# Attention turns in a written-out order on every engine, with the two running sums as separate calls

### What does this kernel compute?

```python
def _attn_ref(q, k, v, a_re, a_im):              # (4, 8, 768, 48) each
    mag = np.sqrt(a_re * a_re + a_im * a_im)
    scale = np.minimum(mag, 0.999) / (mag + 1e-06)
    a_re_n, a_im_n = (a_re * scale, a_im * scale)
    for t in range(S):
        ar, ai = (a_re_n[:, :, t, :, None], a_im_n[:, :, t, :, None])
        new_re = ar * S_re - ai * S_im
        new_im = ar * S_im + ai * S_re
        S_re, S_im = (new_re + k_t outer v_t, new_im)
        y[:, :, t] = q_t @ S_re
# _moe_ref: x (3072, 384); argmax over 8 experts of x @ w_gate + bias;
#   out[mask] = gate * (relu(x[mask] @ w1[e]) @ w2[e]), F = 1024
# _moe2_ref: g = x @ w_gate; (g * sigmoid(g) * (x @ w_val)) @ w_out, F = 1536
```

### What does the change do?

No operation of the computation is added or left out, but for one more load of ScalarE's function table near the end of the attention. Four things change.

The list of calls of every engine is written out to the last turn in a new order, loops and all; also in the first 20 turns, where a list existed, calls change places. `cumulate` becomes `cumulate_ln` and `cumulate_angle`, with a semaphore each. The first wait on GpSimd's constants is for the two triangles (4 steps) in place of all 15 steps, and later users of the other constants wait for them on their own. The input loads are issued in a new order, the decays of the second chunk ahead of the first queries and keys.

```diff
-        c_lt = sem("cumulated_in_psum")
+        c_Lt = sem("cumulated_ln_in_psum")
+        c_lt = sem("cumulated_angle_in_psum")
+        POOL_TRIANGLES = 4
...
-            def cumulate(n, routed):
+            def cumulate_ln(n, routed):
                 m, b = divmod(n, B)
-                k = piece_of(n)
-                pe.wait_ge(c_L, k + 1)
+                if n == 0:
+                    pe.wait_ge(s_pc, POOL_TRIANGLES)
+                pe.wait_ge(c_L, piece_of(n) + 1)
+                after(pe, c_ex, n)
+                after(pe, c_rlc, routed)
+                nc.tensor.matmul(psum[:, 0, 0:DM], causal[:], la[:, m % 3, b], start=True, stop=True).then_inc(c_Lt, 1)
+
+            def cumulate_angle(n):
+                m, b = divmod(n, B)
+                if n == 0:
+                    pe.wait_ge(s_pc, POOL_TRIANGLES)
                 if m == 0:
-                    pe.wait_ge(c_th, k + 1)
+                    pe.wait_ge(c_th, piece_of(n) + 1)
                 else:
                     pe.wait_ge(c_car, m)
-                after(pe, c_ex, n)
-                after(pe, c_rlc, routed)
-                nc.tensor.matmul(psum[:, 0, 0:DM], causal[:], la[:, m % 3, b], start=True, stop=True)
                 after(pe, c_fr, n)
                 nc.tensor.matmul(psum[:, 1, 0:DM], cum_t[:], lb[:, m % 3, b], start=True, stop=True).then_inc(c_lt, 1)
...
             def decays(n):
-                act_e.wait_ge(c_lt, n + 1)
+                act_e.wait_ge(c_Lt, n + 1)
...
-            for u in range(TURN_0, UNITS + 3):
-                if u < UNITS:
-                    transpose(u)
-                if u % 2 == 0 and u >= 4:
-                    rows_and_logits((u - 4) // 2, add_before(u))
-                if 1 <= u <= UNITS:
-                    scores(u - 1)
...
+            cumulate_ln(13, 8)
+            scores(18)
+            transpose(20)
+            cumulate_ln(14, 8)
+            cumulate_angle(13)
+            scores(19)
+            kv(18)
+            y_transposed(18)
+            kv(19)
+            rows_and_logits(8, 15)
+            cumulate_angle(14)
+            y_transposed(19)
...
             load_a(0, 0, (0,))
             load_a(0, 1)
-            load_qk(0, 0)
             load_a(1, 0)
             load_a(1, 1)
+            load_qk(0, 0)
             load_qk(0, 1)
+            load_router()
+            load_v(0)
+            load_qk(0, 3)
             load_qk(0, 2)
+            load_qk(1, 0)
             keep_turns(0, 0)
...
             ln_exp_tables()
+            ln_re(0)
             square_im(0)
-            ln_re(0)
+            inverse_re(0)
+            square_im(1)
             ln_mag2(0)
-            inverse_re(0)
+            ln_re(1)
             inverse_mag(0)
+            inverse_re(1)
             correction(0)
             trig_tables()
             angle(0)
             ln_exp_tables()
-            ln_re(1)
-            square_im(1)
             decays(0)
...
+            trig(5, 0)
+            evacuate(37)
+            ln_exp_tables()
+            exp_batch(0)
...
+            evacuate(40)
+            trig_tables()
+            trig(5, 1)
```

More of the change, by code:

```diff
@@ L557, in _ @@
             move_state(7)
[L559 to L570, removed]
+            pool.wait_ge(c_prod, 12)
+            decay(15)
+            move_state(8)
+            move_state(9)
+            sorting_constants()
+            modality_bias_rows()
+            decay(16)
+            move_state(10)
+            move_state(11)
+            move_state(12)
+            pool.wait_ge(c_prod, 15)
+            decay(17)
+            move_state(13)
+            decay(18)
+            pool.wait_ge(c_prod, 16)
+            decay(19)
+            decay(20)
+            pool.wait_ge(c_prod, 19)
+            decay(21)
+            decay(22)
+            move_state(14)
+            move_state(15)
+            move_state(16)
+            move_state(17)
+            pool.wait_ge(c_prod, 20)
+            decay(23)
+            move_state(18)
+            move_state(19)
             scale_rows()
@@ L681, in _, with load_router @@
+            def load_router():
+                sp.wait_ge(s_pc, POOL_REC)
+                for half in range(2):
+                    sp.dma_start(mix[half * HALF:half * HALF + D, :, D2:MIX],
+                                 moe_w_gate.rearrange("(j f d) e -> f d j e", f=2, d=D)[half]).then_inc(c_mix, 16)
             load_a(0, 0, (0,))
             load_a(0, 1)
-            load_qk(0, 0)
             load_a(1, 0)
             load_a(1, 1)
+            load_qk(0, 0)
             load_qk(0, 1)
+            load_router()
@@ L687, in _ @@
+            load_v(0)
+            load_qk(0, 3)
             load_qk(0, 2)
+            load_qk(1, 0)
             keep_turns(0, 0)
-            load_qk(0, 3)
-            load_v(0)
-            load_qk(1, 0)
+            load_qk(1, 3)
+            load_a(2, 1)
             load_a(2, 0)
-            load_a(2, 1)
+            load_qk(1, 2)
             keep_turns(0, 1)
             spread_decay(0)
[L696 to L699, removed]
@@ new lines, in _ @@
+            load_qk(1, 1)
+            load_qk(2, 1)
+            load_a(3, 1)
+            load_v(1)
+            load_qk(2, 2)
+            load_a(3, 0)
+            keep_turns(1, 0)
+            keep_turns(1, 1)
+            spread_decay(1)
+            load_qk(2, 0)
+            load_router_inputs()
+            load_v(2)
+            load_qk(2, 3)
+            load_a(4, 1)
+            keep_turns(2, 0)
+            load_a(4, 0)
+            keep_turns(2, 1)
+            load_qk(3, 3)
+            load_qk(3, 2)
@@ new lines, in _ @@
+            load_qk(3, 1)
+            spread_decay(2)
+            load_qk(3, 0)
+            load_qk(4, 0)
+            keep_turns(3, 0)
+            keep_turns(3, 1)
+            load_v(3)
+            load_a(5, 0)
+            load_qk(4, 3)
+            load_a(5, 1)
+            spread_decay(3)
+            load_v(4)
+            load_qk(4, 1)
+            load_qk(5, 1)
+            keep_turns(4, 0)
+            spread_decay(4)
+            keep_turns(4, 1)
+            load_qk(5, 0)
+            load_qk(4, 2)
@@ L1149, in _ @@
             rotate(5)
+            mask(9)
+            fraction(8)
             lowest_re(4)
-            fraction(8)
-            add_kv(3)
-            highest_im(3)
[L1154 to L1159, removed]
+            add_kv(4)
+            rotate(6)
+            fraction(9)
+            mag2(4)
+            sum_logits(3)
+            mask(10)
+            rotate(7)
+            mask(11)
+            fraction(10)
@@ new lines, in _ @@
+            sum_logits(8)
+            ratio(5)
+            add_kv(9)
+            ln_a(5)
+            mask(20)
+            mask(21)
+            fraction(15)
+            add_kv(10)
+            sum_logits(9)
+            rotate(12)
+            mask(22)
+            sum_logits(10)
+            mask(23)
+            rotate(13)
+            mask(24)
+            add_carry(4)
+            add_kv(11)
+            fraction(16)
+            mask(25)
+            sum_logits(11)
+            lowest_re(6)
@@ new lines, in _ @@
+            rotate(14)
+            add_kv(12)
+            mask(26)
+            mag2(6)
+            mask(27)
+            fraction(17)
+            rotate(15)
+            sum_logits(12)
+            ratio(6)
+            add_kv(13)
+            fraction(18)
+            mask(28)
+            mask(29)
+            highest_im(5)
+            ln_a(6)
+            sum_logits(13)
+            add_kv(14)
+            fraction(19)
+            rotate(16)
+            mask(30)
+            mask(31)
@@ new lines, in _ @@
+            add_carry(5)
+            rotate(17)
+            add_kv(15)
+            sum_logits(14)
+            fraction(20)
+            rotate(18)
+            mask(32)
+            mask(33)
+            fraction(21)
+            add_kv(16)
+            sum_logits(15)
+            mask(34)
+            route_batch(0)
+            mask(35)
+            count_batch(0)
+            rotate(19)
+            fraction(22)
+            highest_im(6)
+            add_kv(17)
+            mask(36)
+            mask(37)
@@ new lines, in _ @@
+            sum_logits(16)
+            fraction(23)
+            rotate(20)
+            add_kv(18)
+            vote()
+            mask(38)
+            gate_batch(0)
+            mask(39)
+            rotate(21)
+            sum_logits(17)
+            rotate(22)
+            mask(40)
+            mask(41)
+            sum_logits(18)
+            add_kv(19)
+            mask(42)
+            sum_logits(19)
+            mask(43)
+            rotate(23)
+            mask(44)
+            mask(45)
@@ L1247, in _ @@
+            place_batch(0)
+            sum_logits(20)
+            sum_logits(21)
+            count_votes()
+            route_batch(1)
+            count_batch(1)
+            mask(46)
+            mask(47)
+            sum_logits(22)
+            gate_batch(1)
```

(306 more changed lines are left out.)

447 lines of the change are left out of this document (176 added, 271 removed).

### What did one profiled run look like?

How to read it: one execution, slowest core, us unless ns; L and a number is a source line. 1 busy time by engine, 2 the same in 40 slices (tenths; PEclk the granted TensorE clock), 3 DMA queues, 4 the chain that set the end, 5 groups by cost and what they waited for, 6 DMA issues and landing times.

```text
span 978.8 us, 15363 instructions
## 1 busy us (share of the span) xinstructions
PE 923.5 (94%) x6014; PEld 881.4 (90%) x6014; DVE 559.8 (57%) x960; ACT 373.0 (38%) x536; POOL 183.2 (19%) x207
## 2 busy tenths in 40 slices
PE   2799999999879999999999999999999999999996
PEld 0677978888769999999999999999999999999995
DVE  7998787755565666666644545444454544445442
ACT  7997998846443444444431111111111111111111
POOL 7246353533752111100000010100101010010101
PEclk9999999999979999999999999999999999999999
DMA  5554432120378977666601010100001010000000
GB/s 194 144 164 163 93 90 81 19 59 17 115 238 298 313 243 253 223 197 194 187 29 33 8 41 1 49 1 25 25 10 40 1 49 1 25 25 1 25 1 24
DMA packets 68661, 90.56 MB, mean 93 GB/s; under 512 B 26575, under 2 KB 55519, under 8 KB 68580
## 3 DMA queue, kind: packets, MB, share of 16 engines
q1 hardware_dynamic: 57444, 62.91, 21.4%
q0 software_dynamic: 4288, 14.18, 4.1%
q10 hardware_dynamic: 6848, 12.39, 3.7%
HBM read 69.72 MB, written 19.72 MB: 91 GB/s over the span
## 4 chain that ended last, share of the span: by engine, by line
PE 85%; ACT 6%; issue 3%; DVE 2%; POOL 2%; DMA 2%; SPq 0%; POOLq 0%; ACTq 0%; DVEq 0%
PE psum L2076 30%; PE psum L2088 15%; PE psum L2027 10%; PE psum L2040 10%; PE psum L1777 4%; PE psum L1786 4%; PE psum L1822 2%; PE psum L1767 2%; PE psum L1803 2%; PE psum L1825 2%; PE psum L1756 1%; PE psum L1758 1%; ACT L1375 1%; ACT arena L1453 1%; PE psum L1997 1%
## 5 line engine op out<-in xcount | busy, mean ns | idle before, releaser
L2076 PE MATMUL psum<-xT_parts,w_parts 128*128 128x384 f32 x1728 | 318.5, 337 | 1.8 <-issue 1.8
L2076 PEld LDWEIGHTS psum<-xT_parts,w_parts 128*128 128x128 f32 x1728 | 303.9, 188 | 2.1 <-issue 2.1
L1357 DVE TENSOR_TENSOR group_work<-group_work,psum 128x384 f32<-128x384 f32 x96 | 53.3, 555 | 235.0 <-ACT group_work L1734 235.0
L1734 ACT ACTIVATE group_work<-psum 128x384 f32<-128x384 f32 x96 | 47.1, 491 | 364.3 <-PE psum L2076 359.7
L2088 PE MATMUL psum<-w_parts,act_parts 128*128 128x384 f32 x864 | 168.0, 338 | 1.3 <-DVE act_parts L1364 1.2
L2088 PEld LDWEIGHTS psum<-w_parts,act_parts 128*128 128x128 f32 x864 | 152.4, 188 | 4.0 <-DVE act_parts L1364 4.0
L635 POOL DMA_INDIRECT out<-group_work,sorted_id x24 | 23.4, 976 | 535.6 <-ACT group_work L1741 530.7
L2027 PE MATMUL psum<-xT_parts,expert_parts 128*128 128x400 f32 x576 | 117.2, 348 | 1.9 <-DVE expert_parts L1299 1.6
L2040 PE MATMUL psum<-act_parts,expert_parts 128*128 128x400 f32 x576 | 114.8, 343 | 0.0
L2027 PEld LDWEIGHTS psum<-xT_parts,expert_parts 128*128 128x128 f32 x576 | 103.6, 188 | 2.4 <-DVE expert_parts L1299 1.7
L2040 PEld LDWEIGHTS psum<-act_parts,expert_parts 128*128 128x128 f32 x576 | 104.8, 188 | 0.2
(11 more groups left out here) (201 smaller groups left out, 1055.1 us busy)
## 6 DMA issues: line engine op xcount, KB each, us to landing
group_work<-in_w_pieces SPq DMA_DIRECT2D x64, 384.0 KB, 4.0
yT_scratch<-group_work ACTq DMA_DIRECT2D x8, 600.0 KB, 6.3
arena<-in_q_rows SPq DMA_DIRECT2D x24, 192.0 KB, 3.8
arena<-in_k_rows SPq DMA_DIRECT2D x24, 192.0 KB, 4.3
arena<-in_v_rows SPq DMA_DIRECT2D x24, 192.0 KB, 3.6
x_scratch<-x_all SPq DMA_DIRECT2D x24, 192.0 KB, 1.9
group_work<-yT_scratch SPq DMA_DIRECT2D x8, 576.0 KB, 3.8
xs_scratch<-group_work POOLq DMA_DIRECT2D x7, 576.0 KB, 5.4
```

The costliest lines, as they stand in the source:

```text
L1357: link(nc.vector.tensor_tensor(sig[:, w % 2, :], sig[:, w % 2, :], psum[:, w % 2, 0:GW], ALU.mult))
L2076: last = nc.tensor.matmul(psum[:, b, 0:GW], wt[:, i, k, f * P:(f + 1) * P], x_p[:, j, g % 2, k, 0:GW], start=(k == n == 0), stop=(k == KC ...
```

### How long did it take before?

| what | us |
|---|---|
| median of 3 runs (lowest to highest) | 978.32 (977.26 to 978.86) |
| profiled execution | 980.54 |
| its span in the trace | 978.8 |
| TensorE busy over the span | 923.5 (94%) |
| VectorE busy | 559.8 (57%) |
| ScalarE busy | 373.0 (38%) |
| GpSimd busy | 183.2 (19%) |

### What did the forecast say?

TensorE was taken to limit most of the attention, ScalarE and VectorE to set the pace in the first 100 us. Gains of 2 + 2 + 1.5 = 5.5 us off 978.3 gave 972.8 us, range 966.5 to 978.3.

### Did it help?

Faster: a run takes 1.3% less time than it did.

The kernel after takes 965.9 us (median of 4 runs, 963.56 to 966.63) against 978.4 us before (977.26 to 978.86): 12.5 us less, a ratio of 0.987 with a 95% interval of 0.985 to 0.9889.

What follows compares the result with a forecast made beforehand.

Steps and rivals of the forecast that it cites:

- TensorE is the limit and nothing takes work away: Attention: TensorE limits most of the way, busy 144.4 of 150 us from 100 to 250 us; its gain reaches the end almost whole.
- Of the 5.6 us idle from 100 to 250 us, 1.5 us will go: From 100 us on: 1.5 us won from TensorE's 5.6 us idle and the rows matmul's 5.9 us wait for ScalarE.
- at most 5.6 us: From 100 to 250 us: the most a better order could win, TensorE being busy 144.4 of 150 us.
- 4 us in the first 100 us: Start of the attention: 2 us won in the first 50 us and 2 us from 50 to 100 us.
- The low clock that the prediction named as a possible gain: From 50 to 100 us: clock at 0.93; perhaps less of it, within the 2 us expected there.
- ScalarE's idle time in the first 50 us: First 50 us: ScalarE's 6.7 us idle, with VectorE's 8.2 us, bounds what a new order gains; 2 us expected.
- The signals and the constants bring little: Start: TensorE's 12.9 us wait for GpSimd's constants goes, but the ln and exp chain takes most of that time anyway.
- moves rather than vanishes: Start: the 7.8 us wait for the second angle stays in another place, as the same unit's rotation needs that angle.
- A call that is ready stands behind one whose input comes late: Rival, mainly at first queries and keys: TensorE idles 5 us more in first 100 us, about 983 us; slower side 0.15.

### Why the prediction fell short

**The main cause.** The kernel became 12.5 us faster because the new order closes TensorE's waits for the other engines over the whole attention, in the start and in the steady turns alike; no engine has less work. Take ScalarE's copy of turn 47, the last turn, as the mark. In both traces TensorE has as many matmuls behind it there. Up to it the kernel before took 258.4 us with TensorE idle for 33.9, and the kernel after 242.0 us with TensorE idle for 22.8: 11.1 of the 16.4 us of lead are idle time. From turn 20 to turn 47 alone it was 126.0 us with 5.6 idle, and 118.1 us with 0.04 idle. The runs bear it out from both sides. With the old order and the new signals alone the kernel took 976.9 us, so 11 of the 12.5 us are the order. With the old order and one kind of call moved in TensorE's list, the rows matmul behind the scores from turn 20 on, it took 973.3 us, and TensorE's idle time between turns 20 and 47 fell from 5.6 to 2.1 us.

**"TensorE is the limit and nothing takes work away": right.** The number of matmuls is the same, and after the last turn the lead is passed on whole: 16.4 us at turn 47 and 17.0 us at the end of the traces, with 4008 matmuls still to come at turn 47 in both.

**"Of the 5.6 us idle from 100 to 250 us, 1.5 us will go": the step that failed most.** 5.1 us went (144.4 us busy became 149.5). The prediction had read 5.6 us as the most that could be won there, and then gave three quarters of it away without a reason from the rows. The largest wait in it had a plain cure: before the rows matmul TensorE waited up to 1.2 us at a time for ScalarE's copy of y, with scores ready right behind it in the list. The "at most 5.6 us" was itself too low. From turn 20 to 47 the kernel after needs 8.0 us less: 5.5 us are idle time, about 1.4 us are 14 matmuls that it had already run before turn 20 (an estimate at the mean of 0.10 us each), and the last 1.0 us is shorter busy time for the same work. What shortens it was not looked into.

**"4 us in the first 100 us": too small in the traces, and not settled to the microsecond.** The split was off as well. The prediction put 2 us on the first 50 us and 2 us on the next; turn 4 came only 1.5 us sooner (47.8 against 49.3 us), while turns 4 to 8 took 21.3 us in place of 28.0. Turn 8 came 8.2 us sooner and turn 20 8.5 us sooner. Of this, 3.2 us are there with the signals alone, but that kernel's median lies only 1.3 us below that of before; the profiled execution of before ran at about half clock from 70 to 75 us (granted 0.52), while the signals alone had 1.00 from 60 to 100 us and 0.67 from 40 to 50 us. The low clock that the prediction named as a possible gain was thus a matter of the one execution, and over the first 100 us the mean granted clock is 0.95 both before and after. The fair figure for the start is the 5.2 us between the signals alone and the kernel after at turn 20, and some 1.4 us more for the 14 matmuls that the latter has run ahead by then. With the new start, the old rest and the carry copies in time, 3.1 us of that showed in the median (973.8 us). ScalarE's idle time in the first 50 us was the bound that the prediction used; ScalarE's busy time there did rise, from 43.3 to 45.6 us, and TensorE was 41 matmuls further at 50 us. One place can be read off, though no run took it alone: the mask of turn 0 came at 37.0 us and not at 40.4 us. VectorE's guard `highest_im(2)` stood two calls ahead of it before and is now done well earlier, and the longest wait of TensorE for a mask fell from 2.6 to 0.2 us.

**"The signals and the constants bring little": right.** The first sum had waited 12.9 us for GpSimd. With the signals alone it waited 11.9 us, now for its logarithm, and in the kernel after 13.6 us, since ScalarE's new list puts work for the second logarithm ahead of the last steps of the first. The prediction's "moves rather than vanishes" was half right for the 7.8 us wait for the second angle: ahead of the same matmuls TensorE now waits 4.4 us for a logarithm and 1.0 us for the angle. All signals together are worth 1.3 us (0.9988, interval 0.9978 to 0.9998).

**"A call that is ready stands behind one whose input comes late": the right danger, in the wrong place.** The prediction looked for it at the first queries and keys, where it cost nothing that showed in TensorE's waits. It lies at a copy of 3 KB that carries the angle from chunk to chunk. With the new compute lists and the old order of loads the kernel took 975.3 us: the copy was issued at 99.5 us in place of 91.7 us, ScalarE stood 5.1 us, and TensorE behind it. With the two copies alone put ahead again it took 967.2 us. With the new first 18 turns and the old rest, copies late, it was slower than the kernel before, 981.9 us; copies in time, 973.8 us. With the old compute lists the late place cost nothing: ScalarE did not wait for the copy there.

**How start and rest add up.** Over the 976.9 us of the signals alone, the new start alone wins 3.1 us and the new rest alone 3.9 us (973.0 us), both together 11.0 us. The missing 4 us lie mostly where the new start meets the old rest, as far as the traces tell. These are the windows from turn 12 to turn 20, first of the new start with the old rest and the copies in time, then of the kernel after:

```profile
86.96:125.64 38.68, 36.35 (x345) 31.19 (x341) 33.86 (x43) 34.88 (x45) 19.11 (x17) 1.00 0.65 191
86.62:123.94 37.32, 36.90 (x360) 32.57 (x358) 32.49 (x40) 34.01 (x43) 17.75 (x16) 1.00 0.36 97
```

The mixed kernel takes 1.4 us longer for 15 matmuls fewer, and TensorE is idle for 2.3 us in place of 0.4, with one wait of 1.5 us for VectorE. The new rest shows no such loss in its trace: from turn 20 to 47 it wins 6.5 us over the signals alone with as many matmuls, and its median, of four runs from 971.29 to 975.0 us, shows less. No run took the joins away altogether, so this part is read from traces and not tested.

**Lists worked strictly in turn, and the clock behind a wait.** In the kernel with the old start and the new rest, the state sum that TensorE needed ran at 132.4 us, behind a guard and a rotation in VectorE's list, and TensorE waited 3.1 us. The Trainium skill, in PSUM — Partial Sum Buffer, section "Engine vs sequencer instructions", says that the queues of ScalarE, VectorE and GpSimd are strictly first in, first out, and that matmuls start and complete in program order; the trace agrees. In that same kernel the granted clock was 0.50 (1.2 GHz of 2.4) from 135 to 140 us, right behind the wait, where it had been 1.00 up to 130 us. The Trainium skill, in TensorE: Matmul & The Clock Gate, section "What's actually happening", says that the array's clock is halved by default and that activity releases it; the trace agrees. With the state sum put ahead of the guard and the rotation, the wait and the low clock were both gone and the kernel took 973.0 us in place of 978.8.

### What carries over to other kernels?

Where every engine works through its own list, look for short waits of the limiting engine that return each turn, and put a call that is already ready in front of the one that waits: four waits of up to 1.2 us, 3.9 us in all, were worth 3.6 us for one exchange of two calls, repeated through the list. When such waits are found, estimate the gain as most of the idle time in the stretch, and less only where a row says why. Keep the small transfer that another engine waits for ahead of the big ones in the issuing list: with tight lists, a 3 KB copy behind sixteen loads in place of four cost 8 us.

### What was not expected of the hardware?

A wait costs more than itself. In the kernel with the old start and the new rest TensorE waited 3.1 us at 130 us, and behind it the clock stayed at half through at least 5 us in which the engine was busy throughout; eight matmuls took 1.51 us in place of 0.80, and the step from turn 20 to 21 took 13.9 us for 73 matmuls, where the kernel with the state sum ahead took 7.6 us for 82. With the new compute lists and the old order of loads it was alike on a smaller scale: ScalarE's wait of 5.1 us was followed by a granted clock of 0.83 from 105 to 115 us, and putting the copy ahead gave back 8.1 us in the medians.

One mixed order also spread more: the runs of the kernel with the old start and the new rest lie between 973.31 and 982.62 us, those of the kernel before in the same series between 976.86 and 979.10 us. Why was not looked into.
